# Splitting VectorE's two polynomial operations around quotient and product in the last nine pairs

### What is the reference?

```python
h = x @ w_in                                   # 8192 tokens, 192 -> 2048
h2 = h * h
h3 = h2 * h
P = a[0] + a[1] * h + a[2] * h2 + a[3] * h3
Q = 1.0 + np.abs(b[0]) * np.abs(h) + np.abs(b[1]) * h2
g = P / (Q + 1e-06)
out = g @ w_out                                # 2048 -> 192
```

### Which lines change?

In the pairs after `TAIL` + 1 VectorE's order for pair n becomes: second power of pair n + 1, quotient, product, third power of pair n + 1, residue. Before, both powers of pair n + 1 came first. The operations themselves, the buffers and the semaphores are the same, and so are the orders on the other engines.

```diff
-            def polynomial(n):
-                k = n % 2
+            def second_power(n):
                 dve.wait_ge(s_lin, n + 1)
                 V.tensor_tensor(pol_of(n)[:, :], pol_of(n)[:, :], hidden_2_all(n), ALU.mult).then_inc(s_pol2, 1)
+
+            def third_power(n):
                 dve.wait_ge(s_pol2, n + 1)
                 V.scalar_tensor_tensor(pol_3_all(n), pol_of(n)[:, :], coef_a[:, 1:2], hidden_2_all(n),
                                        ALU.add, ALU.mult).then_inc(s_pol, 1)
+
+            def polynomial(n):
+                second_power(n)
+                third_power(n)
...
                 if n + 1 < PAIRS:
-                    polynomial(n + 1)
+                    second_power(n + 1)
                 quotient_hi(n)
                 product(n)
+                if n + 1 < PAIRS:
+                    third_power(n + 1)
                 residue(n)
```

### What does the profiler show before the change?

How to read it: one execution, slowest core, us unless ns; L and a number is a source line. 1 busy time by engine, 2 the same in 40 slices (tenths; PEclk the granted TensorE clock), 3 DMA queues, 4 the chain that set the end, 5 groups by cost and what they waited for, 6 DMA issues and landing times.

```text
span 1230.7 us, 24636 instructions
## 1 busy us (share of the span) xinstructions
PE 1201.0 (98%) x10548; PEld 994.1 (81%) x10548; DVE 1136.7 (92%) x911; ACT 1048.1 (85%) x1056; POOL 616.0 (50%) x270
## 2 busy tenths in 40 slices
PE   9999999999999999999999999999999999999877
PEld 7887888878878787887878978788887878878666
DVE  7689999999999999999999999999999999999998
ACT  7788988889888888988888888888888888888876
POOL 0045554545455455454545545455554545545565
PEclk9999999999999999999999999999999999999989
DMA  9200000000000000000000000000000000000000
GB/s 221 61 15 1 1 28 2 28 2 1 28 1 28 1 26 2 2 28 1 28 2 1 28 1 28 1 12 17 2 28 1 28 2 1 14 1 15 1 1 26
DMA packets 24185, 21.99 MB, mean 18 GB/s; under 512 B 1715, under 2 KB 22797, under 8 KB 24077
## 3 DMA queue, kind: packets, MB, share of 16 engines
q1 hardware_dynamic: 23933, 20.32, 6.1%
q10 hardware_dynamic: 144, 0.10, 0.0%
HBM read 14.12 MB, written 6.29 MB: 17 GB/s over the span
## 4 chain that ended last, share of the span: by engine, by line
PE 56%; DVE 25%; ACT 8%; POOL 6%; issue 4%; DMA 0%; SPq 0%; DVEq 0%; POOLq 0%; ACTq 0%
PE acc L1112 25%; PE h L1048 22%; DVE hi L768 5%; DVE den L780 5%; DVE den L774 4%; DVE pol L786 3%; DVE pol L788 3%; POOL den L425 3%; POOL lo L430 3%; ACT rec L526 3%; ACT rec L532 3%; PE h L943 2%; PE h L1025 2%; DVE lo L794 1%; ACT hi L585 1%
## 5 line engine op out<-in xcount | busy, mean ns | idle before, releaser
L1048 PE MATMUL h<-xs,wa 64*128 64x512 f32 x3944 | 545.0, 389 | 1.7 <-DVE pol L788 1.2
L425 POOL TENSOR_TENSOR den<-den,rec 128x1024 f32<-128x1024 f32 x123 | 296.4, 2410 | 449.7 <-ACT den L514 449.7
L1048 PEld LDWEIGHTS h<-xs,wa 64*128 64x128 f32 x3944 | 392.1, 184 | 85.2 <-DVE pol L788 8.2
L1112 PE MATMUL acc<-hi,wb 64*128 64x512 f32 x2784 | 424.1, 391 | 0.2 <-DVE xs L755 0.2
L430 POOL TENSOR_TENSOR lo<-den,rec 128x1024 fp32r<-128x1024 f32 x122 | 293.2, 2403 | 141.6 <-DVE den L780 141.6
L1112 PEld LDWEIGHTS acc<-hi,wb 64*128 64x128 f32 x2784 | 261.5, 185 | 45.7 <-issue 0.6
L1112 PE MATMUL acc<-lo,wb 64*128 64x512 f32 x1856 | 288.3, 387 | 0.0
L768 DVE SCALAR_TENSOR_TENSOR hi<-pol,coef_a,rec 128x1024 fp32r<-128x1024 f32 x118 | 226.4, 1919 | 35.2 <-issue 18.8
L1112 PEld LDWEIGHTS acc<-lo,wb 64*128 64x128 f32 x1856 | 177.1, 184 | 34.4
L780 DVE SCALAR_TENSOR_TENSOR den<-pol,coef_a,den 128x1024 f32<-128x1024 f32 x118 | 190.1, 1611 | 0.0
L526 ACT ACTIVATE rec<-den,one 128x1024 f32<-128x1024 f32 x123 | 141.4, 1150 | 40.6 <-POOL den L425 40.6
(11 more groups left out here) (150 smaller groups left out, 783.7 us busy)
## 6 DMA issues: line engine op xcount, KB each, us to landing
out<-out_tok SPq DMA_DIRECT2D x15, 384.0 KB, 2.8
spare<-in_x SPq DMA_DIRECT2D x16, 247.5 KB
rec<-in_moe_w_out SPq DMA_DIRECT2D x4, 384.0 KB, 9.5
spare<-in_x SPq DMA_DIRECT2D x16, 82.5 KB
spare<-in_x SPq DMA_DIRECT2D x16, 78.0 KB
pol<-in_moe_w_out SPq DMA_DIRECT2D x3, 384.0 KB, 9.9
den<-in_moe_w_in SPq DMA_DIRECT2D x2, 512.0 KB, 9.6
rec<-in_moe_w_in SPq DMA_DIRECT2D x4, 256.0 KB, 9.1
```

The costliest lines, as they stand in the source:

```text
L425: nc.gpsimd.tensor_tensor(den_of(n)[:, :], den_of(n)[:, :], rec_of(n)[:, :], ALU.mult).then_inc(s_den, 1)
L1048: return T.matmul(dst[:, half, :], wa[m][here, (0, 1, 0, 2, 3)[j], f * P:(f + 1) * P], x_part, start=(j == 0 and rows == half), stop=(j == ...
L1112: return T.matmul(acc[m][:, bank, :], w, g[here, half * COLS:(half + 1) * COLS], start=start and j in (0, 6), stop=pair0 % STEPS == STEPS ...
```

### What were the times without the change?

| | before |
|---|---|
| time, median of 3 runs (lowest to highest) | 1231.12 us (1229.51 to 1233.17) |
| the profiled execution's own time | 1232.38 us |
| its span in the trace | 1230.7 us |
| PE busy | 1201.0 us (98%) |
| DVE busy | 1136.7 us (92%) |
| ACT busy | 1048.1 us (85%) |
| POOL busy | 616.0 us (50%) |
| chain that ended last, whole span | PE 56%, DVE 25%, ACT 8%, POOL 6%, issue 4% |
| chain from 1120 us to the end, largest parts | DVE hi L768 13.8%, DVE den L780 9.1%, DVE den L774 9.0% |

### Did it help?

About level: a run takes 0.4% more time than it did.

The changed kernel took 1236.25 us (median of 5 runs, 1231.57 to 1238.76), the kernel before 1231.12 us (1229.51 to 1233.17): a ratio of 1.004, 95% interval 1.002 to 1.0059. It is slower by 0.4%, and outside the range that was given. The new order holds from pair `TAIL` + 1 on, so the second pair of the tail belongs to it.

A forecast was written before the change was run, and what follows sets the result against it. The prediction took VectorE to set the end, its late pairs following every 6.2 us; a late loss of 1.7 us and an early gain of about 1.5 us summed to about 0, giving 1231.0 us, between 1228.2 and 1234.0.

The forecast's parts named there:

- the sum: Whole kernel: a late loss of 1.7 us against an early gain of about 1.5 us, about 0 in all; within 0.3% 0.83.
- the path: Late pairs: residue begins near 1208.7 instead of 1207.8 and releases TensorE, ScalarE and GpSimd two pairs on.
- late loss: Late pairs: the later residue, spread over two pairs, costs 0.4 us for each of some four pairs, 1.7 us.
- early gain: First pairs: the product that stood still until 1174.67 starts near 1170.9, between two GpSimd operations, gaining about 1.5 us.
- The slower way that was named: Product meets GpSimd in all eight pairs, losing 1.2 us in half of them: about 1236 us; chance of slower 0.09.
- The saved waits: VectorE's pairs: breaking up two waits for a fresh result saves about 0.2 us a pair, at most 1.7 us over eight.
- The quotient's wait for the reciprocal: Late pair: quotient could start at 1203.94, but its reciprocal ends at 1204.86; product starts near 1206.2, GpSimd busy until 1206.46.

### Why was the prediction wrong?

The forecast was no change, 1231.0 us, between 1228.2 and 1234.0 us. Measured were 1236.25 us against 1231.12 us of the kernel before, and in ten further runs 1234.59 us against 1230.47 us.

**Main cause.** The third power now stands between a pair's quotient and its residue, on a loop: a residue ends, TensorE refills the hidden tile that it frees (the up-projection, ten matmuls), ScalarE's five operations follow, then VectorE's quotient, product and residue. The loop turns once in two pairs. Less the up-projection it takes 10.67 to 10.72 us in the changed kernel and 9.63 us when only the third power is moved behind the residue. With an up-projection of 2.56 us it makes 13.23 us for two pairs, where the old order did two pairs in 12.43 us with VectorE as the limit. Late pairs went from 6.2 to 6.6 us, and between the shortest runs of both kernels that makes 2.3 us. With the third power alone put behind the residue the kernel took 1231.89 us beside 1231.27 us of the kernel before (ratio 1.001, 0.9992 to 1.0027), and the shortest run of either was 1229.11 us. The rest of the measured loss goes with falls of TensorE's clock.

**The step that failed: the sum.** The prediction had the path. It let the residue come 0.9 us later, mostly for the third power ahead of it, and hold up what it releases two pairs on. It then set a late loss of 1.7 us against an early gain of 1.5 us and had no term for TensorE's clock. In the short traced executions the loss is 2.4 us and the gain is 0.25 us, and the clock adds to that in most runs. The sum also left out, without a reason, the waits that it had credited with up to 1.7 us; with them it would have come to as much as 1.5 us faster and not to 0.

**The slower way that was named: its number is luck.** The prediction gave 1236 us for the case that VectorE's product stands still against GpSimd in all eight pairs, for 1.2 us in half of them. The first median was 1236.25 us, but no late product did so: they take 1.23 to 1.30 us in every trace of the changed kernel.

**The saved waits: right, and worth nothing.** The prediction credited 0.2 us a pair for breaking up two waits of VectorE (it read 1.24 us from second to third power, where its row gives 1.25). The first pair that the change touches shows it: with TensorE's clock kept up it takes 5.97 us, against 6.22 us in an execution of the old order in which no product stood still. In the later pairs VectorE is not the limit any more, so it idles the saving away and more.

**The quotient's wait for the reciprocal: right.** The prediction said that the quotient would come up against a reciprocal that ends later, and that the product would then meet the end of GpSimd's operation. By its numbers that costs about 0.1 us (1206.46 plus 1.08 us, against 1206.2 plus 1.23 us). In the late pairs of the short traced execution the quotient waits 0.27 to 0.77 us, in longer ones up to 0.97 us, and the product takes 1.25 to 1.28 us instead of 1.23. What lengthens the path is the third power behind the product, 1.04 to 1.09 us per two pairs.

**The late loss: per pair right, count wrong.** The prediction put 0.4 us on each of some four late pairs, 1.7 us. At full clock it was 0.39 us on each of six, 2.4 us. The size is no luck: two pairs take 0.80 us more (13.23 less 12.43 us), where the prediction had 0.9 us.

**The early gain: credited always, there only sometimes.** The prediction took 1.5 us from one row of one trace, a product that GpSimd held for 2.51 us. With TensorE kept at full clock by added matmuls the gain is indeed 1.55 us, and the change costs 0.8 us in all, near to the forecast. But in a short execution of the old order (1229.95 us) an up-projection of 4.09 us shifts GpSimd out of the way, the product takes 1.23 us, and the first pair has no more than 0.25 us to gain. There the change costs 2.3 us.

**TensorE's clock: left out.** The trace of before already showed a granted clock of 0.65 and 0.67 around 1180 to 1190 us, and an up-projection of 4.63 us behind 2.54 us of idle time; no term of the sum used it.

```profile
1182.26 4.63 PE L1025 MATMUL acc<-xs,wa 128*128 128x512 f32 x10 [2.54 <-DVE den L780]
```

The rest of the loss goes with it. An execution of the changed kernel that took 1238.77 us has three slow up-projections, of 3.81 to 4.64 us, that the traced one of 1231.57 us does not have, and last matmuls at the half level. Over 2.56 us each, and with 2.34 us of wait at the end instead of 0.36 us, that adds up to 6.9 of its 7.2 us of longer span. The loop has no slack to take that up, and the old order has little: behind its 4.63 us VectorE waits 1.93 us. With matmuls by zeros added on TensorE (the larger of two numbers of them), the changed kernel took 1233.3 to 1233.4 us and no run more than 1234.4 us, the kernel before 1231.4 us within 0.6 us. In 11 of those 19 runs of the changed kernel the mean clock was still 0.996 or 0.997, and these are the ones of 1233.2 us and more; at 0.999 or 1.000 it took 1231.4 to 1231.95 us.

**How the median divides.** Of the 73 untouched runs of the old order 13 took more than 1234 us, of the 16 of the new order 12. The shortest runs differ by 2.25 us, which is the loop where there is no early gain; the medians of these sets (1231.27 and 1234.93 us) differ by 3.7 us, and the further 1.4 us go with the more frequent long executions. That these are more frequent under the new order is counted, not explained: its late up-projections come behind 1.1 to 1.6 us of idle TensorE in the trace of 1231.57 us, the old order's behind 0.4 to 1.0 us in that of 1229.95 us, but no run varied that gap alone without the rest.

### What carries over to other kernels?

Before an operation is put into a wait of a busy engine, ask whether it thereby comes between a value and the release of the next one. Here VectorE was the limit by only 0.2 us in two pairs (by the estimate of 12.43 less 12.19 us, the loop without the third power), a loop through three engines stood right behind it, and one operation of 1.2 us in that loop made it the limit. An operation that only fills gaps belongs behind the release, not ahead of it. And a term read from one execution (here a product held up by GpSimd) should be asked what it rests on: it hung on the clock of another engine.

### What was not expected of the hardware?

- One slow up-projection made the kernel before shorter: 4.09 us instead of 2.57 us, and the product behind it 1.23 us instead of 2.51 us. With matmuls added that kept the clock up, the product took 2.53 us again.
- The standstill works both ways. Where the product started first (1172.93), GpSimd's operation of 2.40 us took 3.03 us. The Trainium skill, "SBUF — State Buffer", section "Who interferes with whom", says that a VectorE instruction with two SBUF inputs contends with a GpSimd instruction that reads SBUF, and that issue order decides who blocks. The trace agrees: 2.51 us for the product that came second, 3.03 us for the GpSimd operation that did, and 1.27 to 1.29 us for VectorE's quotient with one input in PSUM, whatever GpSimd did.
- Forty-five added matmuls in the tail of the old order cost its median no time that shows (1231.40 us, beside 1231.98 us without them) and cut the spread of its runs from 6.4 us (1229.83 to 1236.18) to 0.6 us. The shortest runs went with the long ones: none of those with the matmuls was under 1231.09 us.
